# Attention, SoLU layer and routed experts on one core: another wait in front of the scores, another order of the experts, a later scatter wait

## The edit

TensorE waits for the seventh exponential (T4) of the next pair, computes tile 3's scores, waits for all nine and computes those of tiles 2 and 0. The key of an expert gets its number of slots, times minus 16, added, so that more slots come earlier; the star stays first by a term of its own; the comparison moves from the early part of the routing to behind the counting of the slots, which then has two more steps. GpSimd's wait for the scatter of a slot, and the freeing of the buffer of scaled rows behind it, move to the next slot, behind that slot's gather; the drain comes ahead of the scatter.

```diff
--- before.py
+++ after.py
@@ -59,7 +59,7 @@
 AHEAD, LEAST, NEAR = 2, 3, 10
 REGION = N + 3 * P
 RECORDS = P + E * REGION
-ONEHOT, DEST, SHIFTED, GATED, STAR, LOGITS, TABLES = (5, 34, 55), (11, 40, 64), (14, 43, 58), (17, 47, 67), 22, (44, 49), 100
+ONEHOT, DEST, SHIFTED, GATED, STAR, LOGITS, TABLES = (5, 34, 55), (11, 40, 64), (14, 43, 58), (17, 47, 67), 22, (44, 49), 102
 SPLITS = WCH // 2
 UNIT_ACT, UNIT_DVE = [0, 2, 3, 4, 5], [1, 6]
 
@@ -566,6 +566,8 @@
                 wait_reg(pool, y_done, s + 2)
                 pool.indirect_dma_start(out_d, bass.IndirectOffsetOnAxis(ap=rows, axis=0), yrow, None,
                                         bounds_check=N - 1, oob_is_err=False).then_inc(sc_done, 16)
+
+            def rows_free(s):
                 wait_reg(pool, sc_done, s * 16 + 16)
                 pool.sem_inc(y_free, 1)
 
@@ -608,6 +610,7 @@
             pool.wait_ge(s_rv, GATED[2])
             scatter_records(2, range(*BATCHES[2]))
             rows_out(0, ahead_rows(0))
+            rows_free(0)
             pool.wait_ge(s_z, 16)
             for u in range(2):
                 pool.wait_ge(st_x2[u], 16 * TILES // 2 + 16)
@@ -619,8 +622,9 @@
 
             def one_slot(s):
                 gather(s + 2)
+                rows_free(s - 1)
+                pool.drain()
                 rows_out(s, idx[:, 1:2])
-                pool.drain()
 
             over_slots(pool, used, one_slot)
             wait_reg(pool, sc_done, used * 16)
@@ -1181,7 +1185,7 @@
                 begin(V.scalar_tensor_tensor(end, ranks, float(E), rel, ALU.mult, ALU.add))
                 yield
                 settle()
-                begin(V.tensor_tensor(before[:, 0], over_mid(end, E), over_last(end, E), ALU.is_lt))
+                begin(V.scalar_tensor_tensor(end, least, -float(E), end, ALU.mult, ALU.add))
                 yield
 
             def logits_out(t):
@@ -1199,6 +1203,8 @@
                 step(V.tensor_scalar(tmp_i[:, 0, :], size, float(P - 1), None, ALU.add))
                 step(V.tensor_scalar(tmp_i[:, 1, :], tmp_i[:, 0, :], 7, None, ALU.arith_shift_right))
                 step(V.tensor_copy(n_sl, tmp_i[:, 1, :]))
+                step(V.scalar_tensor_tensor(rel, n_sl, -float(2 * E), end, ALU.mult, ALU.add))
+                step(V.tensor_tensor(before[:, 0], over_mid(rel, E), over_last(rel, E), ALU.is_lt))
                 step(V.tensor_tensor(before[:, 1], before[:, 0], over_mid(n_sl, E), ALU.mult))
                 step(V.tensor_scalar(busy, n_sl, 1.0, None, ALU.min), lag=1)
                 step(V.tensor_reduce(start, before[:, 1], AX.X, ALU.add))
@@ -1478,8 +1484,10 @@
                     first_product(0, 0)
                 if not last:
                     pe.wait_ge(qk_lo, i * 2 + 4)
+                    pe.wait_ge(exp_done, i * NR + (NR - 2))
+                    scores(i + 1, un, (3,))
                     pe.wait_ge(exp_done, i * NR + NR)
-                    scores(i + 1, un, (3, 2, 0))
+                    scores(i + 1, un, (2, 0))
                 pe.wait_ge(*unit_out(i, 0))
                 unit(i, 2, bank(2))
                 pe.wait_ge(*unit_out(i, 1))
```

## What the kernel has to compute

```python
# B=4, H=8, S=576, D=64; N = B*S = 2304 tokens
scores = (q @ k.T) / sqrt(D);  mask: key block of 64 <= query block of 64
x = softmax(scores) @ v                            # heads side by side: 2304 x 512
h = x @ w_in                                       # 2304 x 1024
solu = h * softmax(h);  ln = (solu - mean) / sqrt(var + 1e-6) * g_ln
x = ln @ w_out                                     # 2304 x 512
logits = unit(x) @ unit(expert_emb).T / tau        # 8 experts
expert_idx = argmax(logits);  gate_w = softmax(logits)[expert_idx]
for e in range(8):                                 # w1[e]: 512 x 1024, w2[e]: 1024 x 512
    out[mask_e] = gate_w * (relu(x[mask_e] @ w1[e]) @ w2[e])
```

## The kernel as it stood

| | |
|---|---|
| time, median of 3 (lowest to highest) | 664.65 us (662.42 to 667.96) |
| the profiled execution | 670.95 us, span 669.2 us |
| mean granted clock | 0.985 |
| PE / PEld busy | 637.2 us (95%) / 527.8 us (79%) |
| DVE / ACT / POOL busy | 443.6 us (66%) / 333.0 us (50%) / 227.0 us (34%) |
| chain that ended last | PE 70%, DVE 9%, ACT 7%, issue 7%, DMA 5%, POOL 1% |

### Profiler output for the unedited kernel

One profiled execution on the slowest core, in us unless ns is written; L12 is line 12 of the kernel. 1 busy time (PEld: TensorE's weight loads), 2 busy tenths in 40 slices (PEclk: granted clock), 3 DMA queues, 4 the chain that ended last, 5 costly groups with the idle time before them and its releaser, 6 DMA issues.

```text
span 669.2 us, 14707 instructions
## 1 busy us (share of the span) xinstructions
PE 637.2 (95%) x4214; PEld 527.8 (79%) x4215; DVE 443.6 (66%) x995; ACT 333.0 (50%) x716; POOL 227.0 (34%) x305
## 2 busy tenths in 40 slices
PE   5999999999999999999999989789999989999995
PEld 4888888888888888878888777678888867887884
DVE  6899999988558998989999857352222277273221
ACT  4788888987454454444445652342221366263211
POOL 4677777765122122211253344111111111111111
PEclk9899999999999999999999989889999999999999
DMA  6233443431301010010122141544111178141101
GB/s 194 84 100 112 137 120 105 118 104 47 126 32 64 31 63 31 32 63 32 63 73 102 52 138 35 187 143 148 60 44 47 47 256 291 57 157 32 47 32 41
DMA packets 33576, 61.02 MB, mean 91 GB/s; under 512 B 9713, under 2 KB 10865, under 8 KB 33410
## 3 DMA queue, kind: packets, MB, share of 16 engines
q1 hardware_dynamic: 29458, 49.77, 23.5%
q0 software_dynamic: 3936, 10.51, 4.8%
q10 hardware_dynamic: 144, 0.29, 0.2%
HBM read 47.24 MB, written 13.84 MB: 91 GB/s over the span
## 4 chain that ended last, share of the span: by engine, by line
PE 70%; DVE 9%; ACT 7%; issue 7%; DMA 5%; POOL 1%; ACTq 0%; DVEq 0%; SPq 0%; POOLq 0%
PE H L1463 15%; PE OE L1622 13%; PE OUT L1519 13%; PE HE L1622 11%; PE ring L1423 4%; PE O L1437 4%; ACT prob L640 4%; PE S L1405 4%; DMA raw<-in_w 3%; PE HTP L1616 2%; PE TR L1539 2%; ACT wx L734 1%; DVE nmax L882 1%; PE XTP L1600 1%; DVE nmax L875 1%
## 5 line engine op out<-in xcount | busy, mean ns | idle before, releaser
L1622 PE MATMUL OE<-wx,t_hi 128*128 (+1 forms) x320 | 104.4, 408 | 4.2 <-DVE t_lo L1286 3.2
L522 POOL TENSOR_SCALAR prob<-prob,rinv 128x512 f32<-128x512 f32 (+2 forms) x144 | 91.0, 648 | 45.2 <-DVE rinv L890 45.2
L1622 PE MATMUL HE<-wx,x_hi 128*128 (+1 forms) x320 | 101.7, 399 | 0.1
L640 ACT ACTIVATE prob<-S,nmax 128x512 f32<-128x512 f32 (+2 forms) x144 | 77.7, 561 | 29.9 <-DVE nmax L875 28.6
L1519 PE MATMUL OUT<-wx,t_hi 128*128 128x512 f32 x288 | 90.7, 396 | 1.0 <-DVE t_lo L1012 1.0
L1022 DVE SCALAR_TENSOR_TENSOR dot<-x,emb_b 128x512 bf16<-128x512 f32 x120 | 90.6, 789 | 0.0
L1463 PE MATMUL H<-wx,x_hi 128*128 128x512 f32 x288 | 81.0, 403 | 0.6 <-ACT prob L640 0.3
L783 ACT ACTIVATE scr<-HE 128x512 f32<-128x512 f32 x40 | 23.8, 596 | 99.5 <-PE HE L1622 98.3
L1622 PEld LDWEIGHTS OE<-wx,t_hi 128*128 128x128 f32 x320 | 57.9, 191 | 16.3 <-issue 4.8
L1286 DVE TENSOR_TENSOR t_lo<-HTP,t_hi 128x512 fp32r<-128x512 f32 x40 | 27.6, 690 | 61.5 <-ACT t_hi L788 61.5
L1622 PEld LDWEIGHTS HE<-wx,x_hi 128*128 128x128 f32 x320 | 58.8, 189 | 11.9 <-DVE x_lo L1281 0.5
(11 more groups left out here) (206 smaller groups left out, 1229.5 us busy)
## 6 DMA issues: line engine op xcount, KB each, us to landing
raw<-in_w SPq DMA_DIRECT2D x40, 512.0 KB, 4.7
x_rows<-x SPq DMA_DIRECT2D x18, 256.0 KB, 2.3
k_raw<-in_kT SPq DMA_DIRECT2D x15, 288.0 KB, 3.1
vm<-in_v_main SPq DMA_DIRECT2D x16, 256.0 KB, 2.6
wraw<-in_w_moe SPq DMA_DIRECT2D x16, 256.0 KB, 3.4
x_rows_ahead<-x SPq DMA_DIRECT2D x14, 256.0 KB, 2.1
q_raw<-in_qT SPq DMA_DIRECT2D x16, 144.0 KB, 3.0
q_raw<-in_qT SPq DMA_DIRECT2D x16, 128.0 KB, 2.8
```

Source lines behind the costliest of these rows:

```text
L522: nc.gpsimd.tensor_scalar(p, p, rinv[:, r:r + 1], 1.0, ALU.mult, ALU.mult).then_inc(norm_done, 1)
L640: nc.scalar.activation(to, scores_of(name), ACT.Exp, bias=nmax[:, r:r + 1], accum_out=psum_[:, r:r + 1]).then_inc(exp_done, 1)
L1622: mm = T.matmul(to, x[:, k, :], wx[:, bass.ds(par, 1), part, chunk, :].rearrange("p o n -> p (o n)"), start=(first and n == 0), stop=(last ...
```

## A guess before measuring

TensorE was taken to bound the kernel, busy 125.09 of 126.00 us in attention, so only its idle time could be won. 664.65 - 1.2 - 2.9 - 0.2 + 0.2 = 660.5 us, in 657.0 to 663.8.

## On the chip

The edit saved 1.3% of the run time.

The changed kernel takes 656.32 us (median of four, 654.35 to 658.49), the kernel before 663.88 us in the same comparison: ratio 0.9871, 95% interval 0.9833 to 0.991, faster by 1.3%. The medians lie 7.6 us apart. The forecast was 660.5 us.

A forecast was written before the change was run, and what follows sets the result against it.

The forecast's parts named there:

- The end: GpSimd's wait for the scatter leaves the slot's end; the next gather waits for VectorE anyway, only the last slot may save 0.2 us.
- Attention: New order of TensorE's waits frees about 0.1 us in each of 15 attention bodies; 1.2 us off.
- Experts: Expert slots: falling size keeps weight splits out of neighbouring slots; three separate splits cost 2.3 instead of 5.2 us, 2.9 off.
- VectorE's two more steps: Routing on VectorE: two more small steps cost up to 0.4 us, partly covered by a wait for a load; 0.2 us taken.
- The strongest way to the other side: Later freeing of the scaled-rows buffer holds up VectorE, passing on 0.4 us in 18 slots: 7.2 us back, time 667.7 us.

## Afterwards

### Why the prediction was wrong

It forecast 660.5 us, at least 657.0 us, and 656.32 us was measured. It had summed 1.2 us for attention, 2.9 us for the experts and 0.2 us for the end of GpSimd's work, less 0.2 us lost to two more steps of VectorE: 4.1 us off, where the medians differ by 7.6 us. Made alone, TensorE's other wait in attention gave 2.0 us (ratio 0.997, 0.9943 to 0.9996), the other order of the experts 2.7 us (0.9959, 0.9928 to 0.9991) and GpSimd's later wait 2.2 us (0.9967, 0.9937 to 0.9996). The product of the three ratios is 0.9896, 6.9 us of 664.9 us; the whole change measured 0.9871 (0.9833 to 0.991), which holds it. So the main cause of the outcome is no single part but three of about equal size, of which the prediction had one at its size, one at a little over half, and one nearly not at all. In the two profiles the stretches of the three parts differ by 1.5, 3.5 and 2.5 us.

Whether the rest, 0.7 us of the 7.6, belongs to the change stays open. The granted clock of the four executions of the kernel after averaged 0.995; that of 35 executions of the kernel before, taken beside the three parts, 0.991. Among those 35 the time goes with the clock: the seven at 0.995 or more took 661.8 us in the mean, the ten below 0.988 took 666.2 us.

**The end: the step that failed.** The prediction said that GpSimd's wait costs nothing inside the slots, which is right, and that at the last slot only 0.2 us can be saved. It gave no row for that 0.2 us; moving the wait alone took 2.2 us off. In the kernel before, GpSimd issued the last scatter, waited until the rows had landed, and only then freed the buffer, drained, walked through the tests of the slots that no expert uses, and closed its loops. With the wait moved all of that runs while the rows travel. From the last scatter's start to the end of the kernel it took 4.87 to 5.62 us with the old wait and 3.06 to 3.60 us with the new one, in seven profiles. Moving only the drain left 5.17 us and the time as it was (ratio 0.9992); jumping over the two tests of unused slots, with wait and drain in their old places, left 4.27 us in its one profile, and the time without a clear difference (ratio 0.9982, 0.9955 to 1.0009). That this stretch is long could have been read from the trace of before: GpSimd's last row starts at 663.58 us, no other follows on any engine, and the span ends at 669.2 us, 5.6 us later, while a scatter of that kind takes 2.8 us from issue to landing in the page. So behind the landing stood, by an estimate from these two figures, some 2.8 us that the prediction did not ask about. The Trainium skill ("Perfetto Trace Analysis", DMA Instruction — SWDGE (GPSIMD)) says that the profiled interval of such an instruction ends with the making of its descriptors and not with the movement of the data; the trace agrees, with a row of 1.03 us and a landing at 2.8 us.

**Attention: right mechanism, size too small.** The prediction took about 0.1 us for each body, by the modelled ends of the transposes, and the 0.91 us of idle in 126 us. The starts said a little more: from the transposes to the scores 1.15 us before and 1.02 us after in the mean of the bodies, 0.13 us for each (in the body that the prediction read, 1.18 and 1.02 us). From the first copy of an attention result to the last it took 149.2 to 149.3 us with the old wait and 147.4 us with the new one, 1.8 us off (147.8 us and 1.4 to 1.5 us off in the other two kernels with the new wait), against 1.2 us forecast, and the first copy itself came some tenths sooner; how much of that is the wait is not shown, as the clock of the first body differs between the profiles. TensorE is now busy for all of 126.00 us of that stretch, so this wait has nothing more to give.

**Experts: right in place and cause, and near in size.** The prediction read that a single-slot expert makes two neighbouring slots split weights, that ScalarE, which works in order, then waits for a load with the hidden rows behind it, and that falling size keeps the splits apart however the last six slots are shared. The six turned out as five and one: behind the first expert's ten slots now come 5, 3, 1 and 1, and the splits fall into slots 10, 15 and 18. From slot 9's first output product to slot 19's it took 130.6 us before and 127.1 us after, 3.5 us less, where 2.9 us was taken; with the order changed alone the whole kernel took 2.7 us less. Single profiles spread: 129.4 to 132.3 us in five with the old order, 126.2 and 127.1 us in the two with the new one. With the order turned to rising size, which makes two neighbouring pairs of splits, it took 133.8 us, and that kernel, which has the other two parts of the change, was no faster than the kernel before (ratio 1.0001). That is the cause shown from both sides: 123.8 us without a split (ten slots of 12.38 us), about 1.1 us for a split by itself ((127.1 - 123.8) / 3), and about 3 to 3.5 us more for each pair of neighbours (130.6 - 127.1 = 3.5; (133.8 - 127.1) / 2 = 3.4, or 3.1 without some 0.6 us that the lower clock cost in that profile).

**VectorE's two more steps: a cost that didn't come.** The prediction took 0.2 us for them. In the kernel before, VectorE waited 0.49 us for ScalarE right behind these steps (ahead of the low part of slot 1's rows); in the kernel after that wait is gone and the low part starts 0.15 us behind ScalarE's end instead of 0.10 us. The steps filled a wait. From slot 0's first output product to slot 1's, where they fall, it took 14.45 to 14.48 us in the five profiles without them and 14.51 to 14.53 us in the three with them.

**The strongest way to the other side** was that the later freeing of the buffer would hold VectorE up in each slot. It didn't: with GpSimd's part alone, ordinary slots stayed 12.38 us apart.

### What to carry to other kernels

Look at the end of a kernel as a stage of its own: take the time from the last transfer's issue to the end of the span, subtract the landing, and ask what an engine still does behind a wait, unused loop turns included. Where an engine works in order and prepares the next weights between parts of the present work, what costs is not the amount of weights but two preparations in a row, since the buffers of the second are not filled yet; order the pieces so that large ones stand ahead of small ones. And read a gap in front of a matmul from the starts of its groups, not from modelled ends: here 0.13 us for each body against 0.1 us.

### What was not expected of the hardware

The wait for the gathered rows of slot 2 varied from profile to profile. Their gather is issued within 0.4 us of the first of four weight loads of 512 KB each, and landed after 4.64 to 7.13 us in the eight profiles (5.39 us in the kernel after, 6.50 us in the kernel before); the first output products of slots 1 and 2 were 15.0 to 18.6 us apart. It doesn't go with GpSimd's part of the change: of three kernels with GpSimd's new wait two had 15.0 and 15.7 us and the third 18.2 us. The two profiled spans differ by 9 us more than the medians. Up to the first copy of an attention result the kernel after is 2.2 us ahead, from the last copy to slot 0's first output product 1.5 us, and from there to slot 3's 5.3 us, which holds this wait. The clock bears on all three. It stood at 0.50 from 14 to 18 us in the profile of the kernel before:

```profile
14.00:18.00 4.00, 3.60 (x20) 2.53 (x20) 2.20 (x5) 2.23 (x7) 3.22 (x7) 0.50 0.56 152
```

0.50 is the lower level, 1.2 GHz, and 1.00 is 2.4 GHz. In all kernels TensorE was busy for only 1.5 to 2.2 of the 4 us from 10 to 14 us, waiting for the first exponentials, and what followed was granted either level.

The same goes for the time just ahead of the slots. Between 382 and 390 us the mean clock was 0.79 in four profiles and 1.00 in the other four. From the last copy to slot 0's first output product the four at 0.79 took 224.6 to 224.8 us and the other four 223.2 us, whatever their part of the change: about 1.5 us for the lower level there. Weight splits in neighbouring slots may cost clock too. Of the six profiles with such slots three had a mean clock of 0.72 to 0.86 between 540 and 552 us, where TensorE's longest wait was 2.9 to 3.4 us; the other three, with 2.2 to 2.5 us, had 1.00, and so had the two whose splits stand apart. That the longer wait is the cause is not shown.
